# A three-layer kernel with the opening of its first layers put in another order on all engines

## What was changed

Tile 2's early operands get memory of their own (`early2`), and tile 3's go where tile 0's were. The mask for the first selection has its own small load on ScalarE's queue. The loads are issued in another order: constants after tile 1's operands, tile 2's operands before and after weight piece 1, v of tile 1 and tile 3's operands ahead of piece 4. On TensorE the fillers between the first scores go, and tile 2's scores (its first group into two other banks) stand in their place; tile 0's product with w_in runs by passes: all products with win_hi first, then those with win_lo. `hidden` waits for x_hi at its start, and for xt_lo only before the first product that reads it. The lists of ScalarE, VectorE and GpSimd are reordered: among others piece 3 of win_lo goes from VectorE to GpSimd (whose pieces of win_lo are now made 256 columns at a time), and the copies of tile 2's x move up. No arithmetic is added or left out but the fillers. The host packs the first arrays to match, and E_ROWS is 128, so nothing is cut.

```diff
@@ -147,6 +148,7 @@
         fold_bits = at("fold_bits", SPARE, [P, 2, 4, P], F32R)
         unit = at("unit", SPARE + 4608, [P, P], F32R)
         early = [at(f"early{g}", W_AT0 + 4 * E_SLOTS * P * g, [P, E_SLOTS, P]) for g in range(2)]
+        early2 = [at(f"early2_{g}", OUT1 + 40960 + 4096 * g, [P, 8, P]) for g in range(2)]
         stage = at("stage", W_AT0 + 8 * E_SLOTS * P, [P, STAGES, PIECE])
 
 
...
@@ -252,8 +254,15 @@
 
         s_view, h_view = (x.rearrange("p a (b s k) -> p (a b) s k", b=2, s=2) for x in (scores, ps_h))
 
+        spare_view = banks[:, 4:6, :].rearrange("p a (b s k) -> p (a b) s k", b=2, s=2)
+
+        def a_is(a, tiles):
+            return isinstance(a, int) and a in tiles
+
         def score_view(a, g):
 
+            if a_is(a, (2, 3)) and g == 0:
+                return spare_view
             return h_view if isinstance(a, int) and a < 2 and g else s_view
 
         Q, Q_POS = 1, 2
...
@@ -272,7 +281,7 @@
 
         def win_lo(n):
 
-            return (win_lo_pool, win_lo_pool, win_lo_dve, win_lo_dve)[n], (1, 2, 1, 2)[n]
+            return (win_lo_pool, win_lo_pool, win_lo_dve, win_lo_pool)[n], (1, 2, 1, 3)[n]
 
         def qk_units(a, g):
 
...
@@ -335,15 +344,15 @@
 
         @block.sync
         def _(sp):
-            def load_first(g, slots):
-                sp.dma_start(early[g][:, 0:slots, :].rearrange("p s k -> p (s k)"),
-                             first_d[g, :, 0:slots * P]).then_inc(early_in[0][g], 16)
+            def load_first(g):
+                sp.dma_start(early[g][0:E_ROWS, 0:E_MASK, :].rearrange("p s k -> p (s k)"),
+                             first_d[g]).then_inc(early_in[0][g], 16)
 
             def load_early(t, g):
-                n, into = t % 2, early[g]
-                wait(sp, scores_ready, 2 * (t - 1) + g + 1 if t > 1 else 0)
-                into = into[:, 0:E_MASK, :] if n == 0 else into[:, E_MASK + 1:E_SLOTS, :]
-                sp.dma_start(into.rearrange("p s k -> p (s k)"), early_d[t - 1, g]).then_inc(early_in[n][g], 16)
+                if t == 3:
+                    sp.wait_ge(scores_ready, 2 + g + 1)
+                into = (None, early[g][:, E_MASK + 1:E_SLOTS, :], early2[g], early[g][:, 0:E_MASK, :])[t]
+                sp.dma_start(into[0:E_ROWS].rearrange("p s k -> p (s k)"), early_d[t - 1, g]).then_inc(early_in[t][g], 16)
 
             def load_qk(t, g):
                 sp.wait_ge(qk_done, qk_units(t - 1, g))
@@ -387,27 +396,27 @@
                 return dram[t] if isinstance(t, int) else dram[ds(t, 1)].rearrange("a p n -> (a p) n")
 
             def opening():
-                load_first(0, E_MASK + 1)
-                load_first(1, E_MASK)
-                sp.dma_start(const[:, :], const_d).then_inc(const_in, 16)
+                load_first(0)
+                load_first(1)
                 load_early(1, 0)
                 load_early(1, 1)
+                sp.dma_start(const[:, :], const_d).then_inc(const_in, 16)
                 load_piece(0)
+                load_early(2, 0)
+                load_v(0, 0)
                 load_piece(1)
-                load_v(0, 0)
+                load_early(2, 1)
                 load_piece(2)
-                load_early(2, 0)
                 load_piece(3)
+                load_v(1, 1)
+                load_early(3, 0)
+                load_early(3, 1)
                 load_piece(4)
-                load_early(2, 1)
-                load_piece(5)
                 for g in range(2):
                     load_last_k(g)
+                load_piece(5)
                 load_piece(6)
-                load_v(1, 1)
-                load_early(3, 0)
                 load_piece(7)
-                load_early(3, 1)
                 load_qk(4, 0)
                 load_v(2, 0)
                 load_qk(4, 1)
...
@@ -553,29 +562,41 @@
             def keep_warm(n):
 
                 for _ in range(n):
-                    mm(ps_x2[:, 0:P], solu[:, 0, 0:P], solu[:, 0, 0:P], start=True, stop=True)
+                    mm(ps_x[:, 0:P], solu[:, 0, 0:P], solu[:, 0, 0:P], start=True, stop=True)
+
+            rows = slice(0, E_ROWS)
 
             def first_scores(g):
 
                 pe.wait_ge(early_in[0][g], 16)
                 into = ps_h if g else scores
                 for i in range(4):
-                    last = mm(into[:, i // 2, i % 2 * 256:i % 2 * 256 + P], early[g][:, E_Q[0][i], :],
-                              early[g][:, E_K[0][i], :], start=True, stop=True)
+                    last = mm(into[:, i // 2, i % 2 * 256:i % 2 * 256 + P], early[g][rows, E_Q[0][i], :],
+                              early[g][rows, E_K[0][i], :], start=True, stop=True)
                 last.then_inc(scores_ready, 1)
 
-            def early_scores(a, g):
+            def early_scores(a, g, heads=range(4)):
 
                 u = 2 * a + g
-                pe.wait_ge(early_in[a % 2][g], 16 * (a // 2 + 1))
-                wait(pe, selected, u if u > 4 else u - 1)
-                into = ps_h if a < 2 and g else scores
-                for i in range(4):
+                pe.wait_ge(early_in[a][g], 16)
+                if a != 2 or g:
+                    pe.wait_ge(selected, u - 1 if a != 2 else u - 2)
+                into = ps_h if a < 2 and g else banks[:, 4:6, :] if a > 1 and g == 0 else scores
+                for i in heads:
                     at = into[:, i // 2, i % 2 * 256:(i % 2 + 1) * 256]
-                    even, odd = E_K[0][i], E_K[1][i]
-                    keys = early[g][:, even:odd + 1:odd - even, :]
-                    last = mm(at, early[g][:, E_Q[a % 2][i], :], keys, start=True, stop=True)
-                last.then_inc(scores_ready, 1)
+                    if a == 1:
+                        even, odd = E_K[0][i], E_K[1][i]
+                        keys = early[g][rows, even:odd + 1:odd - even, :]
+                        last = mm(at, early[g][rows, E_Q[1][i], :], keys, start=True, stop=True)
+                        continue
+                    other = early[g][rows, E_MASK + 1:E_SLOTS, :] if a == 2 else early[g][rows, 0:E_MASK, :]
+                    of_odd = [n - E_MASK - 1 for n in (E_Q[1][i], E_K[1][i])]
+                    queries = early2[g][rows, E_Q[0][i], :] if a == 2 else other[:, of_odd[0], :]
+                    for odd in range(2):
+                        keys = early2[g][rows, E_K[0][i], :] if odd == 0 else other[:, of_odd[1], :]
+                        last = mm(at[:, odd * P:(odd + 1) * P], queries, keys, start=True, stop=True)
+                if heads[-1] == 3:
+                    last.then_inc(scores_ready, 1)
 
             def qk_scores(a, g):
 
...
@@ -632,15 +653,39 @@
                                       start=of_p is p_own, stop=of_p is sides[-1][1])
                 last.then_inc(x_ready, 1)
 
+            def first_pass(c, l, r, n):
+
+                return mm(ps_h[:, n, :], xt[l][:, c, :], win[r][:, c, n * 512:(n + 1) * 512],
+                          start=c == 0 and l == 0 and r == 0, stop=c == CM - 1 and r == 1)
+
+            def first_of_hi(chunks):
+
+                for c in chunks:
+                    pe.wait_ge(win_hi, c + 1)
+                    for l in range(2):
+                        if c == 0 and l == 1:
+                            pe.wait_ge(x_done, 1)
+                        for n in range(2):
+                            first_pass(c, l, 0, n)
+
+            def first_of_lo():
+
+                for n in range(2):
+                    for c in range(CM):
+                        if n == 0:
+                            pe.wait_ge(*win_lo(c))
+                        last = first_pass(c, 0, 1, n)
+                    last.then_inc(h_ready, 1)
+
             def hidden(t, n, odd, chunks=range(CM)):
 
-                if n == 0 and chunks[0] == 0:
-                    pe.wait_ge(x_done, t + 1)
+                if n == 0:
+                    pe.wait_ge(x_hi, t + 1)
                     wait(pe, solu_done, t)
                 for c in chunks:
-                    if is_at(t, 0) and n == 0:
-                        pe.wait_ge(*win_lo(c))
                     for k, (l, r) in enumerate(PASSES):
+                        if n == 0 and c == 0 and k == 2:
+                            pe.wait_ge(x_done, t + 1)
                         last = mm(ps_h[:, n, :], xt[l][:, c, :], win[r][:, c, n * 512:(n + 1) * 512],
                                   start=c == 0 and k == 0, stop=c == CM - 1 and k == 2)
                 if chunks[-1] == CM - 1:
...
@@ -778,27 +823,28 @@
                 keep_warm(7)
                 first_scores(0)
                 first_scores(1)
-                keep_warm(6)
                 early_scores(1, 0)
+                early_scores(1, 1)
                 pe.wait_ge(const_in, 16)
                 transpose_probs(0, 0)
-                early_scores(1, 1)
+                early_scores(2, 0, range(0, 2))
                 transpose_probs(0, 1)
-                keep_warm(4)
+                early_scores(2, 0, range(2, 4))
```

(63 more changed lines are left out.)

## What the kernel has to compute

```python
def reference(q, k, v, w_in, w_out, g_ln, w_gate, w_val, w_out2):
    rel = pos[:, None] - pos[None, :]
    scores = q @ k.T / sqrt(64) + slopes * -abs(rel)
    attn = softmax(where((rel >= 0) & (rel < 128), scores, -1e9))
    x = merge_heads(attn @ v)                      # 2304 x 512
    h = x @ w_in                                   # 512 -> 1024
    solu = h * softmax(h)
    x = layer_norm(solu) * g_ln @ w_out            # 1024 -> 512
    return (silu(x @ w_gate) * (x @ w_val)) @ w_out2   # 512 -> 1536 -> 512
```

## Where the time went without the edit

| | |
|---|---|
| time, median of 3 runs | 718.43 us (717.4 to 719.78) |
| profiled execution | 717.54 us, span in the profile 715.6 us |
| TensorE matmul busy | 708.2 us (99%) |
| VectorE busy | 477.4 us (67%) |
| ScalarE busy | 410.4 us (57%) |
| GpSimd busy | 391.2 us (55%) |
| granted TensorE clock | full in every slice |

### Profiler output for the unedited kernel

The page is one execution under the profiler, slowest core; times in us unless marked ns, Lnnn a source line. Parts: engine busy times, 40 slices in busy tenths (PEclk is TensorE's granted clock), DMA queues, the critical chain, the costliest instruction groups (busy, mean ns, idle before and its releaser), DMA issues.

```text
span 715.6 us, 12902 instructions
## 1 busy us (share of the span) xinstructions
PE 708.2 (99%) x4718; PEld 678.1 (95%) x4718; DVE 477.4 (67%) x848; ACT 410.4 (57%) x842; POOL 391.2 (55%) x400
## 2 busy tenths in 40 slices
PE   8999999999999999999999999999999999999998
PEld 7879999999999998999999999999999999999998
DVE  5987777767777777746966554645555699754650
ACT  6997777677777776674634343344433487245340
POOL 3785554544455455885848976849566947300000
PEclk9999999999999999999999999999999999999999
DMA  8826654655555435224223423505226765896812
GB/s 321 293 104 220 218 210 177 201 197 207 194 177 189 177 133 179 84 95 154 89 104 107 168 95 107 184 30 185 85 101 243 266 231 193 319 324 207 278 67 89
DMA packets 57562, 125.25 MB, mean 175 GB/s; under 512 B 4768, under 2 KB 31136, under 8 KB 57504
## 3 DMA queue, kind: packets, MB, share of 16 engines
q1 hardware_dynamic: 55392, 121.33, 48.3%
q10 hardware_dynamic: 2112, 3.15, 1.3%
HBM read 75.04 MB, written 34.21 MB: 153 GB/s over the span
## 4 chain that ended last, share of the span: by engine, by line
PE 94%; DMA 3%; DVE 2%; ACT 0%; issue 0%; POOL 0%; SPq 0%; POOLq 0%
PE banks L693 37%; PE banks L854 18%; PE banks L679 15%; PE banks L644 12%; PE banks L630 4%; DMA early<-in_early 2%; PE banks L665 2%; PE banks L596 2%; PE banks L597 2%; PE banks L615 1%; PE banks L577 1%; DMA ln_bits<-solu 1%; PE banks L613 0%; DVE stats L1260 0%; PE banks L663 0%
## 5 line engine op out<-in xcount | busy, mean ns | idle before, releaser
L693 PE MATMUL banks<-xs_hi,w_hi 128*128 128x384 f32 x504 | 169.5, 336 | 0.0
L693 PE MATMUL banks<-xs_hi,w_lo 128*128 128x384 f32 x504 | 169.3, 336 | 0.0
L693 PE MATMUL banks<-xs_lo,w_hi 128*128 128x384 f32 x504 | 169.1, 336 | 0.0
L693 PEld LDWEIGHTS banks<-xs_hi,w_hi 128*128 128x128 f32 x504 | 94.7, 188 | 0.5 <-DVE xs_lo L1291 0.3
L693 PEld LDWEIGHTS banks<-xs_lo,w_hi 128*128 128x128 f32 x504 | 94.7, 188 | 0.0
L693 PEld LDWEIGHTS banks<-xs_hi,w_lo 128*128 128x128 f32 x504 | 94.7, 188 | 0.0
L679 PE MATMUL banks<-lnt_hi,wout_hi 128*128 128x256 f32 (+1 forms) x288 | 85.2, 296 | 0.0
L854 PE MATMUL banks<-lot_hi,wo_hi 128*128 128x384 f32 x252 | 84.7, 336 | 0.0
L854 PE MATMUL banks<-lot_hi,wo_lo 128*128 128x384 f32 x252 | 84.5, 335 | 0.0
L854 PE MATMUL banks<-lot_lo,wo_hi 128*128 128x384 f32 x252 | 84.4, 335 | 0.0
L872 ACT ACTIVATE g_sum<-banks 128x384 f32<-128x384 f32 x84 | 41.2, 490 | 74.6 <-PE banks L693 58.5
(11 more groups left out here) (116 smaller groups left out, 1723.4 us busy)
## 6 DMA issues: line engine op xcount, KB each, us to landing
lot_raw<-unit_scratch SPq DMA_DIRECT2D x63, 384.0 KB, 4.7
qk_raw<-in_qk SPq DMA_DIRECT2D x28, 768.0 KB, 4.1
unit_scratch<-st_sums SPq DMA_DIRECT2D x18, 576.0 KB, 4.8
ln_bits<-solu SPq DMA_DIRECT2D x30, 256.0 KB, 2.5
fold_bits<-fold SPq DMA_DIRECT2D x28, 256.0 KB, 2.3
unit_scratch<-st_even SPq DMA_DIRECT2D x18, 384.0 KB, 2.5
unit_scratch<-st_odd SPq DMA_DIRECT2D x18, 384.0 KB, 3.2
w_raw<-in_wb SPq DMA_DIRECT2D x12, 512.0 KB, 3.5
```

The lines of the kernel that those rows point to most:

```text
L693: last = mm(ps[n % 2], w_of[l][:, k * P:(k + 1) * P], x_of[r][:, k * HALF:(k + 1) * HALF], start=start and k == 0 and i == 0, stop=k == 1 ...
```

## Expected

TensorE was taken to bound the kernel from about 50 us on, with ScalarE full in the opening before the handover. 1.8 us lost against 1.2 + 0.4 + about 1.0 gained made 0.8 us less: 717.6 us, range 715.0 to 719.5.

## Measured

The edit cost 0.85% of the run time.

The kernel became slower: 724.38 us (median of 5, 723.23 to 725.73) against 718.52 us (median of 5) for the kernel before on the same chip. The ratio is 1.0085, with a 95% interval of 1.0071 to 1.0099. The prediction was 717.6 us, range 715.0 to 719.5.

A forecast was written before the change was run, and what follows sets the result against it.

The forecast's parts named there:

- the change can only move the handover: TensorE bounds the kernel from about 50 us on, its work there unchanged; only the moment the opening hands over can move.
- TensorE's fillers and early waits, put at 3.5 us: Opening, TensorE alone: fillers, 1.23 us wait for tile 2's operands and their scores go; about 3.5 us, hardly let through by ScalarE.
- The 1.2 us credited for ScalarE's wait at tile 2's second scores: Opening, ScalarE: its 1.16 us of idling before it copies tile 2's second scores goes, counted as 1.2 us gained.
- 0.4 us was credited at weight pieces: Opening, ScalarE: some tenths of its earlier idling at weight pieces go, counted as 0.4 us gained.
- The price of piece 1 behind 768 KB of other loads: Opening, loads: tile 2's first operands and v come ahead of weight piece 1, so ScalarE waits until about 14.8; 1.8 us lost.
- ScalarE's later stretch as full and unchanged: ScalarE works 4.97 of 5.00 us from 35 to 40, work not reduced; handover moves by no more than its earlier idling.
- The 1.0 us credited to the product by passes and to the early copies of tile 2's x: Tiles 1 and 2: both edits take the two small losses left, some 0.5 to 1 us, summed as about 1.0 gained.
- The strongest way to the other side: Piece 1 lands in time; the opening gives back 1.9 us at the product's start and some tile 2 wait: about 3 us, 715.4 us.
- slower had a chance of 0.13: Whole kernel: chance of 0.13 that the change makes it slower by over 0.3%.

## Looking back

### Why the prediction was wrong

The main cause of the loss is that the scores of tiles 2 and 3 were moved ahead in TensorE's fixed list, and the loads of their operands with them, ahead of weight pieces on a queue that is full (406 GB/s from 10 to 15 us, 365 from 20 to 25); and that two items in the lists of GpSimd and ScalarE were swapped so that the late pieces hold up other work. ScalarE then stands idle for 1.44, 1.39 and 4.24 us at weight pieces 1, 4 and 5, and the opening hands over at 57.03 us instead of 50.65. With GpSimd's multiplications for piece 5, ScalarE's normalisation of tile 0, and the scores with their loads put back, the kernel took 720.42 us (ratio to the kernel before 1.0024 [1.0014, 1.0034]) instead of 724.38 (1.0085 [1.0071, 1.0099]): some 4.4 of 6.1 us, by the ratios. This is shown for the three together; only the multiplications were undone alone, and that step is not clear of the noise.

- That the change can only move the handover held: 6.4 us of the 6.8 us that the span grew lie before it.
- That TensorE's fillers and early waits, put at 3.5 us (the wait and the scores named for it come to 1.23 + 1.99 = 3.2), are no gain by themselves, as ScalarE is full behind them, held. The product with w_in began 0.5 us earlier, and nothing of it reached the end. The 1.2 us credited for ScalarE's wait at tile 2's second scores did go as a wait, but the copy behind it ran at 27.81 instead of 27.41, so it gave nothing; and where 0.4 us was credited at weight pieces, the waits there grew.
- The price of piece 1 behind 768 KB of other loads was right in kind and a little large: 1.8 us forecast, 1.44 measured. The Trainium skill, "DMA: Bandwidth & Descriptors", section "Queues, rings and completion order", says that an engine of the DMA takes the descriptors of one ring in their order; the trace agrees, as far as piece 1, with 768 KB put ahead of it, was copied as it landed at 14.37 instead of at 12.91.
- The step that failed is the account stopping there. The prediction followed the new load order to weight piece 1 and asked nothing of pieces 4 and 5, ahead of which v and 1 MB of tile 3's operands had been moved. ScalarE waited 1.39 us for piece 4; with that load alone put first the wait was gone, and the kernel took 723.48 us (1.0074). With GpSimd's multiplications and the normalisation put back, piece 5 was issued at 18.42 and landed 8.1 us later; before the change it was issued at 17.91, and GpSimd used it at 23.01, 5.1 us later, without a wait.
- It took ScalarE's later stretch as full and unchanged ("the handover moves by no more than its own earlier idling"). That bounds a gain and not a loss. The lists of the other engines were not followed: GpSimd's 3.23 us of multiplications for piece 5 had gone behind piece 4's subtraction, from 23.01 to 33.77. ScalarE needs their result for its copy of piece 5 and does nothing else while it waits, 4.24 us. With them alone put back the wait was gone, and the kernel took 722.40 us, 2.0 us less than the changed one (1.3 by the ratios, 1.0067 and 1.0085, whose intervals overlap). This is the term that the sum lacked.
- It gave 2.0 us at most and not 4.2, since more lay behind it. GpSimd, with piece 3's subtraction new in its list, was free for the multiplications only at 25.35 and then waited 1.17 us for piece 5, so that they began at 26.52; and the normalisation of tile 0 stood ahead of piece 6, whose 2.4 us of work had filled the time until GpSimd's factor is ready. ScalarE waited 2.36 us there. With that undone too the kernel took 721.56 us (1.0048).
- The 1.0 us credited to the product by passes and to the early copies of tile 2's x did not appear; neither was tried alone, and it was the upper end of the prediction's own "0.5 to 1 us". Tile 2's x and tile 3's sums on VectorE now come ahead of tile 1's statistics, which, with the multiplications, the normalisation and the scores with their loads put back, began at 43.79 instead of 41.08. ScalarE waits 0.76 us for the factor that follows from them, where it hadn't waited. About 0.8 us more comes by way of GpSimd, whose subtractions for w_in were cut into four and got piece 3 as well. Both are read from the traces and weren't tried alone.
- The strongest way to the other side was sought among gains (715.4 us). Beyond piece 1 no loss was priced, and slower had a chance of 0.13.

Could a better load order alone have saved the change? Not in the orders that were tried, all with GpSimd's multiplications put back. With piece 1 first TensorE waited 1.9 us for tile 2's operands, and the kernel took 723.81 us. With pieces 4 and 5 first it waited 1.5 to 2.1 us for tile 3's, and the kernel took 721.9 us with piece 3 on GpSimd, 721.5 with it on VectorE, and 722.3 with the normalisation put back as well. In each of the orders tried somebody waited for operands that TensorE's list asks for early.

How the 4.4 us divide among the three parts (multiplications, normalisation, scores with their loads) isn't well known: they were undone one on the other, the steps are 1.3, 1.4 and 1.7 us by the ratios, and each ratio is uncertain by 0.7 to 1.2 us.

### What to carry to other kernels

A filler's place on TensorE is free only for work whose operands have landed anyway. Where the load queue is full, every operand that a moved item needs earlier makes all loads behind it later by its bytes over the rate (as an estimate, 768 KB at the 400 GB/s read here: 2 us; piece 1, copied at 12.91 us before, was waited for until 14.37), so follow the new order of the loads to its end, to each consumer. When lists of several engines are reordered at once, go through them item by item and ask of every swap what filled the wait before; a bound by the busiest engine's work limits the gain and says nothing of the loss.

### What the runs showed of the hardware

**The clock fell after TensorE was at work again.** Windows of 1 us of the changed kernel, the clock in the last column but two:

```profile
38.00:39.00 1.00, 0.00 (x0) 0.00 (x0) 0.33 (x2) 1.00 (x3) 1.00 (x2) 1.00 0.00 0
...
41.00:42.00 1.00, 1.00 (x9) 1.00 (x8) 1.00 (x3) 0.97 (x2) 1.00 (x1) 0.74 0.00 0
...
43.00:44.00 1.00, 1.00 (x7) 1.00 (x7) 0.75 (x2) 1.00 (x2) 0.95 (x1) 0.50 0.00 0
...
45.00:46.00 1.00, 1.00 (x22) 1.00 (x20) 0.91 (x1) 0.97 (x5) 1.00 (x1) 1.00 0.58 166
```

TensorE was idle for 2.48 us, resumed at 40.43 at the full clock, and at about 41.5 the grant fell to half, 1.2 of 2.4 GHz, until 44.9. A pair of tile 3's scores took 0.64 us instead of 0.39. The Trainium skill, "TensorE: Matmul & The Clock Gate", section "What's actually happening", says that being throttled is the default and activity releases it; the fall behind 2.48 us without products, and the full clock from 44.9 us on, with TensorE at work again, agree. Here it probably cost little, as ScalarE was the one that was late: it worked on without a wait until about 51 us, and TensorE waited 0.30 us for others at 47.06.

**The first operands landed later.** TensorE began its first scores at 4.29 us before the change and at 4.9 to 5.7 in the changed kernels, which load the mask (64 KB) on ScalarE's queue beside them. The DMA rate from 2 to 3 us was 355 GB/s before, 138 in the changed kernel and 216 in the run with the multiplications put back, where the first scores also took 3.79 us:

```profile
5.26 3.79 PE L574 MATMUL banks<-early 128*128 128x128 f32 x16 [0.84 <-DMA early<-in_first]
```

before, 2.60 for the same 16 products. The recorded clock is full in both. Of the ten traces with the separate mask load five have 3.7 to 3.8 us there and five about 2.4, and with the normalisation put back too, which changes nothing before this stretch, they took 2.4 again, so this is no effect of an edit. Whether the mask load makes the operands late wasn't tried. Where piece 1 is late anyhow, it costs nothing: ScalarE copied it at 14.37 in the changed kernel, whose first selection began at 6.34, and at 14.59 in this run, at 7.51.

**GpSimd and VectorE slow each other.** The one that began second took longer. In the run with the multiplications put back, VectorE's subtraction of piece 2 (19.37 to 20.66, 1.29 us) was under way when GpSimd began to scale tile 1's probabilities at 19.53: 2.03 us, and its next instruction began 1.99 us after it. In the changed kernel the scaling began first, at 18.73, and took 1.04 us; VectorE's subtraction, begun at 19.14, took 1.71. With piece 1's load first as well, it began at 20.70 with GpSimd idle, and took 1.22. The Trainium skill, "GPSIMD Engine Reference", section "Key points", says that the two share their interfaces to SBUF and contend when VectorE reads two operands from there; these runs agree.
